# Expert outputs kept with features in the partitions: folding, weighing and splitting moved between engines

## What was changed

The output of a unit stays with its features in the partitions. The values are laid out as high, low for even experts and as low, high for odd ones, so that the two experts of a pair have their features in different halves of the partitions. ScalarE copies one half of a unit's product into `osum`, VectorE adds the other half from PSUM. GpSimd makes the weights of a pair of units (reciprocal sum times gate, repeated over 64 columns), TensorE transposes them (two transposes per pair), ScalarE copies them out, and GpSimd multiplies twice (once into the high part of `ont`, once in place) and subtracts, which gives the split operand of `wo`. The folding matmuls and the transposes of the outputs are gone. Even and odd units use a bank each for the values' product, and the step list places the copy and the addition one tile after the product, the weights another tile later. The reciprocals are taken for four columns at once. The list of the normalisation is shorter, and begins one tile later. Some small tiles share buffers, and a column of zeros is broadcast where a block of zeros was read.

```diff
-        return ([[("turn_on", a)], []] + more + [[("wo", a)], [("stats", a)], [("turn_on", z)], [("xn", a)]] + more
-                + [[("wo", z)], [("turn_xn", a)], [("stats", z)], []] + more + [[("xn", z)], [("turn_xn", z)]])
+        return ([[("wo", a)], []] + more + [[("stats", a)], [("wo", z)], [("xn", a)]] + more
+                + [[("stats", z)], [("turn_xn", a)], []] + more + [[("xn", z)], [("turn_xn", z)]])
...
-    NORM_FROM, NORM_THIN = 2 * E + 3, 4 * E
+    NORM_FROM, NORM_THIN = 2 * E + 4, 4 * E + 1
...
+        if n % 2 == 1 and n >= 3:
+            MIXTURE.append(("half", n // 2 - 1))
+        if n % 4 == 2 and n >= 6:
+            MIXTURE.append(("share", n // 2 - 2))
...
-            MIXTURE.append(("back", n // 2 - 1))
+            MIXTURE.append(("join", n // 2 - 1))
...
-        order = [("up", 0), ("values", UNITS - 1), ("up", 1), ("back", UNITS - 1), ("up", 2)]
+        order = [("up", 0), ("values", UNITS - 1), ("up", 1), ("half", UNITS - 1), ("join", UNITS - 1), ("up", 2),
+                 ("share", UNITS - 1)]
...
-        vh = sb("vh", [P, NC, E, 2, HD], fp32r)
-
-        fs = sb("fs", [P, 7 * 512])
+
+        vh = sb("vh", [P, NC, EP, 4, HD], fp32r)
+        v_high, v_low = vh[:, :, :, 0:4:3, :], vh[:, :, :, 1:3, :]
...
-        on = fs[:, 0:1536].rearrange("p (n c) -> p n c", n=NC)
-        xn = fs[:, 4 * E * HD:4 * E * HD + DM]
-        px = [fs[:, 1536 + T * r:1536 + T * (r + 1)] for r in range(2)]
-        ot = [fs[:, 3072 + 256 * r:3328 + 256 * r] for r in range(2)]
-        ont = sb("ont", [P, 2, EP * P], fp32r)
+
+        ont = sb("ont", [P, OR, 2, MT], fp32r)
+        px = sb("px", [P, 2, T])
+        osum = sb("osum", [P, 2, MT])
+        share = sb("share", [P, MT])
+        xn = sb("xn", [P, DM])
...
+        def outputs(u):
+
+            return bank((B_AV, B_ON)[u % 2], MT)
...
+            def mixture(step, n, b):
+                if step == "values" and n % 2 == 1:
+
+                    q = n // 2
+                    if q == 0:
+                        pool.wait_ge(s["gate_step"], (b + 1) * GATE_STEPS)
+                    pool.wait_ge(s["rs_fix"], 2 * (b * PAIRS + q) + 2)
+                    if q > 0:
+                        pool.wait_ge(s["share_done"], b * PAIRS + q)
+                    k, c0 = q % EP, tile_at(4 * q)[1]
+                    g.tensor_tensor(weigh[:, :, :].rearrange("p c (a d) -> p c a d", a=2),
+                                    rs[:, 4 * q:4 * q + 4].rearrange("p (a c) -> p c a", a=2)
+                                    .unsqueeze(3).to_broadcast([P, 2, 2, HD]),
+                                    gw[:, c0:c0 + 2, 2 * k:2 * k + 2].unsqueeze(3).to_broadcast([P, 2, 2, HD]),
+                                    ALU.mult).then_inc(s["scl_done"], 1)
+                elif step == "share":
+                    q = n // 2
+                    pool.wait_ge(s["sum_done"], b * UNITS + n + 1)
+                    pool.wait_ge(s["share_out"], b * PAIRS + q + 1)
+                    if q >= OR:
+                        pool.wait_ge(s["wo_done"], b * NC + 2 * ((q - OR) // EP) + 2)
+                    g.tensor_tensor(ont[:, q % OR, HI, :], osum[:, q % 2, :], share[:, :], ALU.mult)\
+                        .then_inc(s["ont_hi"], 1)
+                    g.tensor_tensor(osum[:, q % 2, :], osum[:, q % 2, :], share[:, :], ALU.mult)\
+                        .then_inc(s["ont_mul"], 1)
+                    pool.wait_ge(s["ont_hi"], b * PAIRS + q + 1)
+                    pool.wait_ge(s["ont_mul"], b * PAIRS + q + 1)
+                    g.tensor_tensor(ont[:, q % OR, LO, :], osum[:, q % 2, :], ont[:, q % OR, HI, :].bitcast(fp32),
+                                    ALU.subtract).then_inc(s["ont_lo"], 1)
...
-                elif step == "values":
-                    u = n
+                elif step == "half":
+
+                    u, q, even = n, n // 2, n % 2 == 0
                     act.wait_ge(s["av_done"], b * UNITS + u + 1)
-                    if u >= 2:
-                        act.wait_ge(s["j_done"], b * UNITS + u - 1)
-                    copy(ot[u % 2], bank(B_AV, 2 * P)).then_inc(s["ot_done"], 1)
-                elif step == "turn_on":
-                    w = n
-                    act.wait_ge(s["onT_done"], b * NC + w + 1)
-                    if w > 0:
-                        act.wait_ge(s["wo_done"], b * NC + w)
-                    copy(ont[:, HI, :], bank(B_T, EP * P)).then_inc(s["ont_hi"], 1)
+                    if q >= 2:
+                        act.wait_ge(s["ont_lo"], b * PAIRS + q - 1)
+                    to, fr = (slice(0, HD), slice(HD, P)) if even else (slice(HD, P), slice(0, HD))
+                    copy(osum[to, q % 2, :], outputs(u)[fr, :]).then_inc(s["half_done"], 1)
+                elif step == "share":
+                    q = n // 2
+                    act.wait_ge(s["share_done"], b * PAIRS + q + 1)
+                    if q > 0:
+                        act.wait_ge(s["ont_mul"], b * PAIRS + q)
+                    copy(share[:, :], bank(B_ON, MT)).then_inc(s["share_out"], 1)
...
-                elif step == "values":
-
+                elif step == "values" and n % 2 == 1:
+
+                    q = n // 2
+                    cols = rs[:, 4 * q:4 * q + 4]
+                    dve.wait_ge(s["exp_done"], b * TILES + 4 * q + 4)
+                    vec.tensor_scalar_add(cols, cols, 1e-9).then_inc(s["rs_fix"], 1)
+                    dve.wait_ge(s["rs_fix"], 2 * (b * PAIRS + q) + 1)
+                    vec.reciprocal(cols, cols).then_inc(s["rs_fix"], 1)
+                elif step == "join":
                     u = n
-                    cols = rs[:, 2 * u:2 * u + 2]
-                    dve.wait_ge(s["exp_done"], b * TILES + 2 * u + 2)
-                    vec.tensor_scalar_add(cols, cols, 1e-9).then_inc(s["rs_fix"], 1)
-                    dve.wait_ge(s["rs_fix"], 2 * (b * UNITS + u) + 1)
-                    vec.reciprocal(cols, cols).then_inc(s["rs_fix"], 1)
-                elif step == "back":
-                    u = n
-                    if u == 0:
-                        dve.wait_ge(s["gate_step"], (b + 1) * GATE_STEPS)
-                    dve.wait_ge(s["rs_fix"], 2 * (b * UNITS + u) + 2)
-                    dve.wait_ge(s["j_done"], b * UNITS + u + 1)
-                    for sl in range(2):
-                        e, i = tile_at(2 * u + sl)
-                        ins = vec.tensor_scalar(on[:, i, e * HD:(e + 1) * HD], psum[:, B_ON, sl * HD:(sl + 1) * HD],
-                                                rs[:, 2 * u + sl:2 * u + sl + 1], gw[:, i, e:e + 1],
-                                                ALU.mult, ALU.mult)
-                    ins.then_inc(s["on_done"], 1)
-                elif step == "turn_on":
-                    dve.wait_ge(s["ont_hi"], b * NC + n + 1)
-                    low(ont[:, LO, :], ont[:, HI, :], bank(B_T, EP * P)).then_inc(s["ont_lo"], 1)
+                    rows = slice(HD * (u % 2), HD * (u % 2) + HD)
+                    dve.wait_ge(s["half_done"], b * UNITS + u + 1)
+                    vec.tensor_tensor(osum[rows, u // 2 % 2, :], outputs(u)[rows, :], osum[rows, u // 2 % 2, :],
+                                      ALU.add).then_inc(s["sum_done"], 1)
...
-                    if u > 0:
-                        pe.wait_ge(s["ot_done"], b * UNITS + u)
+                    if u > 1:
+                        pe.wait_ge(s["sum_done"], b * UNITS + u - 1)
+                    if u > 1 and u % 2 == 1:
+                        pe.wait_ge(s["share_out"], b * PAIRS + u // 2)
                     for j in range(last_j + 1):
                         lo_col = P if j == last_j else 0
                         for a in (HI, LO):
-                            ins = mm(psum[:, B_AV, lo_col:2 * P], vh[:, j, e, :, :].rearrange("p a d -> p (a d)"),
+                            ins = mm(outputs(u)[:, lo_col:MT], vh[:, j, e // 2, 2 * (e % 2):2 * (e % 2) + 2, :].rearrange("p a d -> p (a d)"),
                                      probs_t[:, u % 2, a, j, lo_col:2 * P],
                                      start=j == 0 and a == HI, stop=j == last_j and a == LO)
                     ins.then_inc(s["av_done"], 1)
-                elif step == "back":
-                    u = n
-                    pe.wait_ge(s["ot_done"], b * UNITS + u + 1)
-                    if u > 0:
-                        pe.wait_ge(s["on_done"], b * UNITS + u)
+                elif step == "share":
+
+                    q = n // 2
+                    pe.wait_ge(s["scl_done"], b * PAIRS + q + 1)
+                    pe.wait_ge(s["sum_done"], b * UNITS + n + 1)
                     for sl in range(2):
-                        ins = mm(psum[:, B_ON, sl * HD:(sl + 1) * HD], ot[u % 2][:, sl * P:(sl + 1) * P], twice[:, :],
-                                 start=True, stop=True)
-                    ins.then_inc(s["j_done"], 1)
-                elif step == "turn_on":
-                    w, n = n, chunk_at(n)
```

(102 more changed lines are left out.)

## The program it belongs to

```python
logits = x @ w_gate                        # (B, 768, 4); the best 2 of 4 experts are kept per position
...
w = np.exp(sel); w /= w.sum(-1, keepdims=True) + 1e-09
for e in range(E):
    q, k, v = x @ wq[e], x @ wk[e], x @ wv[e]
    scores = scale * (q @ k.transpose(0, 2, 1))          # causal mask follows
    a = np.exp(scores - scores.max(-1, keepdims=True))
    a /= a.sum(-1, keepdims=True) + 1e-09
    ye = a @ v @ wo[e]
    out += (weight of e at this position, or 0) * ye
...
xn = (x - mu) / np.sqrt(var + 1e-06) * g_ln
out = x + np.maximum(xn @ w_ch1, 0.0) @ w_ch2
```

## The kernel as it stood

| | |
|---|---|
| median of three runs | 815.29 us (813.04 to 816.25) |
| profiled execution, its own time | 811.93 us |
| span of the profiled execution | 810.1 us |
| TensorE matmul busy | 734.4 us, 91% |
| TensorE weight load busy (overlaps the matmuls) | 682.6 us, 84% |
| VectorE busy | 502.4 us, 62% |
| ScalarE busy | 285.3 us, 35% |
| GpSimd busy | 95.1 us, 12% |
| granted TensorE clock | 0.99 of full speed |

### Its profile

The page is one execution under the profiler, slowest core; times in us unless marked ns, Lnnn a source line. Parts: engine busy times, 40 slices in busy tenths (PEclk is TensorE's granted clock), DMA queues, the critical chain, the costliest instruction groups (busy, mean ns, idle before and its releaser), DMA issues.

```text
span 810.1 us, 18000 instructions
## 1 busy us (share of the span) xinstructions
PE 734.4 (91%) x6512; PEld 682.6 (84%) x6512; DVE 502.4 (62%) x1429; ACT 285.3 (35%) x725; POOL 95.1 (12%) x139
## 2 busy tenths in 40 slices
PE   2677898999999989999999989899999998999995
PEld 2566788999898978899898878799989987889995
DVE  3994788446665588645667478844676568854321
ACT  0113577321111477422111257622111157743110
POOL 9996000010000000000000000001000000000000
PEclk9989999999999999999999999999999999999998
DMA  9995300003544300002353410000442030000000
GB/s 182 168 179 103 75 1 1 2 18 51 83 66 65 100 2 2 1 1 54 45 99 47 96 41 1 1 2 21 66 73 40 13 88 1 1 2 1 21 20 19
DMA packets 123122, 37.48 MB, mean 46 GB/s; under 512 B 118512, under 2 KB 118752, under 8 KB 123024
## 3 DMA queue, kind: packets, MB, share of 16 engines
q1 hardware_dynamic: 116512, 25.58, 20.2%
q0 software_dynamic: 3344, 10.23, 4.1%
q10 hardware_dynamic: 3168, 0.39, 0.5%
HBM read 25.17 MB, written 4.72 MB: 37 GB/s over the span
## 4 chain that ended last, share of the span: by engine, by line
PE 70%; DVE 10%; issue 6%; SPq 6%; ACT 5%; DMA 2%; DVEq 0%; ACTq 0%; POOL 0%; POOLq 0%
PE psum L1048 19%; PE psum L1061 18%; PE psum L941 5%; PE psum L990 4%; PE psum L944 3%; PE psum L978 3%; PE psum L1021 3%; PE psum L896 2%; PE psum L880 2%; DVE x_all L615 2%; PE psum L860 2%; SPq L358 2%; DVE nm L733 2%; ACT x_all L502 2%; SPq L350 2%
## 5 line engine op out<-in xcount | busy, mean ns | idle before, releaser
L1048 PE MATMUL psum<-qk,w 128*128 128x256 f32 x1296 | 184.3, 286 | 0.0
L1061 PE MATMUL psum<-w,qk 128*128 128x384 f32 x864 | 179.6, 344 | 0.2
L1048 PEld LDWEIGHTS psum<-qk,w 128*128 128x128 f32 x1296 | 168.5, 188 | 3.3 <-issue 1.2
L1061 PEld LDWEIGHTS psum<-w,qk 128*128 128x128 f32 x864 | 145.0, 188 | 4.0 <-issue 2.9
L794 DVE SCALAR_TENSOR_TENSOR qk<-psum,qk 128x256 fp32r<-128x256 f32 x144 | 60.9, 423 | 140.7 <-ACT qk L575 138.2
L575 ACT ACTIVATE qk<-psum 128x256 fp32r<-128x256 f32 x144 | 55.2, 383 | 248.0 <-PE psum L1048 248.0
L502 ACT ACTIVATE x_all<-psum 128x512 fp32r<-128x512 f32 (+3 forms) x152 | 65.8, 455 | 99.8 <-PE psum L908 68.5
L615 DVE TENSOR_TENSOR x_all<-psum,x_all 128x512 fp32r<-128x512 f32 (+3 forms) x152 | 75.2, 508 | 20.2 <-ACT x_all L502 18.4
L615 DVE TENSOR_TENSOR qk<-psum,qk 64x384 fp32r<-64x384 f32 (+1 forms) x88 | 48.9, 556 | 37.5 <-ACT qk L502 36.3
L537 ACT ACTIVATE fs<-psum,nm 128x640 f32<-128x640 f32 (+2 forms) x96 | 60.9, 634 | 25.4 <-DVE nm L733 24.5
L978 PE MATMUL psum<-ident,fs 128*128 128x128 f32 x336 | 54.5, 279 | 10.8 <-DVE x_all L615 6.0
(11 more groups left out here) (117 smaller groups left out, 1012.0 us busy)
## 6 DMA issues: line engine op xcount, KB each, us to landing
q_swap<-qk SPq DMA_DIRECT2D x32, 192.0 KB, 3.5
ld<-in_alpha_dram SPq DMA_DIRECT2D x24, 192.0 KB, 3.2
ld<-in_q_dram SPq DMA_DIRECT2D x24, 192.0 KB, 4.0
ld<-in_k_dram SPq DMA_DIRECT2D x24, 192.0 KB, 4.6
stage<-in_moe_w_ch_dram POOLq DMA_DIRECT2D x12, 384.0 KB, 4.8
out_dram<-x_wide POOLq DMA_DIRECT2D x24, 192.0 KB, 2.2
ldv<-in_v_dram SPq DMA_DIRECT2D x22, 96.0 KB, 4.3
ldv<-in_v_dram SPq DMA_DIRECT2D x22, 64.0 KB, 3.6
```

The costliest lines, as they stand in the source:

```text
L1048: ins = mm(bank(B_UP[m % 2], MT), w1[:, wa, kt, f * P:(f + 1) * P], xnt[:, xa, kt, c0:c0 + MT], start=kt == 0 and wa == xa == HI, stop=kt ...
L1061: ins = mm(bank(B_ACC[t], DM), hid(m)[:, ha, t * P:(t + 1) * P], w2[:, wa, f, :], start=f == 0 and ha == wa == HI, stop=f == FT - 1 and wa ...
```

## Forecast, written ahead of the run

The prediction took TensorE and VectorE, both almost full in the attention tiles, as the limit. Of 28 us removed from TensorE, 10 us return as waits, leaving 18 us: 797 us, range 787 to 808 with 8 chances in 10.

## Measured

Change in run time: +1.5%.

The change makes the kernel slower: 827.11 us median (824.73 to 828.43) against 815.45 us (813.04 to 816.25) for the kernel before, a ratio of 1.0154 with a 95% interval of 1.0132 to 1.0176. The forecast was 797 us.

A forecast was written before the change was run, and what follows sets the result against it.

The forecast's parts named there:

- TensorE and VectorE are both almost full, so work counts if it leaves both: Attention tiles: in two 17 us windows TensorE is busy 16.1 and 14.6 us, VectorE 14.1 and 14.5 us.
- TensorE loses 28 us: Attention tiles: the two folding matmuls per unit go, 7.0 us in one batch, 28 us in four.
- The weight transposes wait 0.3 us each, 7 us in all: Attention tiles: they wait for VectorE's addition after its split, 0.3 us six times per batch, 7 us in all.
- GpSimd takes 4 us per pair against 8 us of four tiles, so it hides: Attention tiles: four GpSimd passes of 256 columns per pair of units, estimated at 1 us each, delay nothing.
- The forecast's way to a slower kernel: Passes of 2 us fill GpSimd; TensorE waits 1.15 us more at 24 pairs, 27 us, about 824 us; slower 0.10.
- The half copies: ScalarE in the attention tiles: 256 columns at 382 ns each, 4.6 us for twelve, so ScalarE stays level.
- the additions: VectorE in the attention tiles: twelve additions of 256 columns at 424 ns, 5.1 us.
- The wait of the first down projection for the last weights: End of each attention stage: a further transpose and copy delay it about 0.8 us, 3 us in all.

## Afterwards

### Why the prediction was wrong

The forecast was 797 us and the time was 827 us, slower by 1.5%. The main cause has two halves. First, the work that was removed lay almost wholly outside the path, the chain of steps that sets the time: with the folding matmuls left out of the old kernel altogether, the time was 813.5 us, a ratio of 0.9985 (0.9965 to 1.0005). Second, the steps that were put in stand on it: with the list that begins with the output projection one tile later, the ratio to the old kernel was 1.0042 instead of 1.0154, and with the transposes of the weights also moved behind the values it was 0.9972. These two moves are worth 1.12% and 0.70%, 9.1 and 5.7 us, and together more than the slowdown. Not all of that is in the attention stages, which grew by 12.4 us in four: there each move gave back 3.2 us in the profiles, and 6.0 us stayed. The first move also shortened the stretch of up and down projections, by 1.0 us a batch.

**"TensorE and VectorE are both almost full, so work counts if it leaves both."** This is the step that failed. TensorE was busy 46.3 us of a 52.4 us attention stage, but the folding matmuls in it mostly filled time in which it would have waited for the high and low part of the probabilities. With them left out of the old kernel, its busy time in the stage fell by 4.9 us and the stage by 0.9 us; over the span, its waits for VectorE went from 5.7 to 14.6 us at the values and from 6.0 to 11.6 us at the probability transposes. The chain of waits of the old kernel could have told it: two large tiles are a round of 4.56 us (transposes 0.47 us, ScalarE's copy 0.61, VectorE's split 0.70, transposes 0.77, values 1.36, then scores) without folding in it, and from 291 to 335 us that chain holds two groups of folding matmuls, 0.39 and 0.66 us: about the 0.9 us by which the stage shrank when they went. VectorE's 2.2 us less in a stage (44.15 to 41.90) did not count either: its scaled evictions held 2.1 us of that chain, but the additions that replace them hold 1.9 us of the new one (297 to 344 us), and the GpSimd passes, new in it, 4.3 us. The Trainium skill, Perfetto Trace Analysis, section Identifying the Most-Contended Engine, says that the busy share of the matmuls is not a good measure of how near a kernel is to its limit, because pipelined instructions look smaller in the trace. This case agrees that the share misleads, though by another way: TensorE was 91% busy, and yet the work could go without a gain, because waits took its place.

**"TensorE loses 28 us."** As a sum of rows it was right, but a group's busy time counts in full what overlaps with the matmuls ahead and behind: with the folding left out, the busy time of the stage fell by 4.9 us, not 7. Of these about 1 us a stage was on the path.

**"The weight transposes wait 0.3 us each, 7 us in all."** They waited 17.8 us in 20 waits, up to 1.4 us: the sum comes from VectorE after its split, and TensorE was there earlier, having less to do. What they cost is less than that wait: when they were moved behind the values (in the kernel with the later list), 20.7 us of waiting at them went, 14.6 us came back at the values for VectorE's split, and the time fell by 5.7 us. So the wait was mis-sized by more than half, and that the cost comes near 7 us is luck: what stood ahead of the values was the addition (0.44 us) and the transposes (0.44 us), and not a wait of 0.3 us.

**"GpSimd takes 4 us per pair against 8 us of four tiles, so it hides."** The passes were faster than estimated: 0.61 us for the weights, then 0.76, 0.73 and 0.73 us. The Trainium skill, GPSIMD Engine Reference, section Elementwise — side-by-side cycle accounting, gives about 2.6 cycles per element for an operation with two inputs, at 1.2 GHz an estimate of 0.55 us for 256 columns before dispatch; the trace, with 0.61 to 0.76 us, agrees in size. But load was the wrong question. It is the delay that counts: behind the transposed weights, ScalarE's copy and three GpSimd passes in a row stand ahead of the output projection, in the chain of the kernel after:

```profile
318.50 0.39 ACT share L546
...
318.96 0.73 POOL ont L510
319.70 0.69 POOL osum L512
...
320.54 0.72 POOL ont L516
...
321.30 1.31 PE psum L1046 x6
```

That is 2.8 us from copy to projection, longer than the step list left for it, and TensorE stood 10.0 us in 8 waits with ready tiles behind. The forecast's way to a slower kernel named this wait, but only for passes of 2 us, and gave slower a chance of 0.10; passes of 0.7 us were enough. That its 824 us lies near the measured 827 us is luck: GpSimd was busy 12.9 us of a 55.4 us attention stage, not full.

**What held.** The half copies took 378 ns (382 forecast) and the additions 419 ns (424). The wait of the first down projection for the last weights was 2.3 us in all, against 3 us. VectorE was hardly slowed with GpSimd's work beside it: its splits took 511 ns on average over the span, 508 before.

**What stays open.** From the first scores to the end the two profiles differ by 9.6 us of their 12.9; the first scores came at 94.13 us instead of 90.83. Most of these 3.3 us are TensorE's clock: in the kernel after it was granted 0.50 from 80 to 84 us, and one group of projections ahead of the scores took 9.43 us instead of 6.98, first in the kernel before and then in the kernel after:

```profile
78.33 6.98 PE L944 MATMUL psum<-wvg_s,x_all 128*128 128x260 f32 x54 [2.91 <-DVE qk L615]
```

```profile
79.18 9.43 PE L979 MATMUL psum<-wvg_s,x_all 128*128 128x260 f32 x54 [2.83 <-DVE qk L661]
```

In the other kernels, whose code up to there is the same, the group took 6.67 to 8.10 us, so this differs from one execution to the next. The clock does not explain the slowdown: of the four runs of the kernel after, the longest had the lowest mean clock (828.4 us at 0.977, 828.2 at 0.974), but the one at 0.987 took 824.7 us, where thirty runs of the kernel before took 811.9 to 819.9 us. Why the attention stages stay 1.5 us longer than before with both moves was not tried; nor were which of ScalarE's copy and VectorE's split in the round binds, and the move behind the values without the later projection.

### What to carry to other kernels

An engine at 90% in a stage of dependent steps may be filling its waits: before work is removed from it, look in the chain of waits for that work, and count only what stands there. A step handed to an idle engine is priced by its delay to the next reader and by what stands in order behind that reader, not by that engine's load; place each new consumer behind work that is already ready. To test such a gain, leave the removed work out of the old kernel before building the rest.

### What the runs showed of the hardware

With the weight transposes one tile later and the projection in its old place the kernel took 854 us (848.9 in the profiled execution, against 824.7 for the kernel after). The waits that went at the weight transposes and came at the projection nearly cancel (16.4 and 18.3 us). TensorE waited 3.63 us for GpSimd there, and its granted clock fell. Windows of 2 us around that wait (length, busy us and instructions of TensorE, its weight load, VectorE, ScalarE, GpSimd, then clock and DMA):

```profile
329.00:331.00 2.00, 0.00 (x0) 0.00 (x0) 0.87 (x2) 1.28 (x4) 1.29 (x2) 1.00 0.00 0
331.00:333.00 2.00, 0.96 (x3) 0.96 (x4) 0.00 (x0) 0.00 (x0) 0.84 (x2) 0.66 0.00 0
333.00:335.00 2.00, 2.00 (x9) 2.00 (x8) 0.00 (x0) 0.49 (x1) 0.00 (x0) 0.50 0.00 0
335.00:337.00 2.00, 2.00 (x18) 1.91 (x17) 1.37 (x4) 1.05 (x3) 0.07 (x1) 0.99 0.01 4
```

After the idle stretch the clock is 0.50, 1.2 GHz instead of 2.4, and then 0.99 again. The six matmuls of the projection after that wait took 2.29 us, where they took 1.31 us in the kernel after. Over the span TensorE's busy time was 733.4 us for the same 6320 instructions that took 717.6 us there, 15.8 us more. In the second attention stage of the kernel after, the longest wait was 1.53 us and the clock stayed at 1.00. One wait's length does not settle it: with the half copy behind the exponential the clock fell to 0.50 after waits of 0.67, 0.71 and 1.11 us within 5 us of each other:

```profile
340.00:342.00 2.00, 1.21 (x6) 0.81 (x5) 1.30 (x3) 1.41 (x5) 1.41 (x2) 0.50 0.00 0
```
